# Sink-window attention and two FFNs: a block's first product, tile 5's scores and the first mask

**Profile.** One profiled execution on the slowest core, in us unless ns is written; L12 is line 12 of the kernel. 1 busy time (PEld: TensorE's weight loads), 2 busy tenths in 40 slices (PEclk: granted clock), 3 DMA queues, 4 the chain that ended last, 5 costly groups with the idle time before them and its releaser, 6 DMA issues.

```text
span 638.5 us, 10225 instructions
## 1 busy us (share of the span) xinstructions
PE 618.7 (97%) x3652; PEld 520.0 (81%) x3652; DVE 348.7 (55%) x738; ACT 318.3 (50%) x683; POOL 111.3 (17%) x159
## 2 busy tenths in 40 slices
PE   9979999898999999999999999999999999999997
PEld 5767777677778888887887888999989898989896
DVE  4853444444434455422278356867686767665662
ACT  5763454545544655432344355646464645544432
POOL 3431122222222414115057200000000000000000
PEclk9999999899999999999999999999999999999999
DMA  4622237243421322213088653343444644445301
GB/s 155 230 88 67 83 92 190 77 138 100 119 51 35 100 82 79 89 34 107 1 278 293 212 180 124 120 154 126 147 139 134 207 133 148 138 141 206 118 1 67
DMA packets 25697, 79.52 MB, mean 125 GB/s; under 512 B 3248, under 2 KB 3376, under 8 KB 25648
## 3 DMA queue, kind: packets, MB, share of 16 engines
q1 hardware_dynamic: 25264, 78.80, 38.1%
q10 hardware_dynamic: 384, 0.07, 0.1%
HBM read 70.47 MB, written 8.39 MB: 123 GB/s over the span
## 4 chain that ended last, share of the span: by engine, by line
PE 88%; DVE 6%; issue 3%; ACT 2%; POOL 0%; ACTq 0%; DVEq 0%; POOLq 0%
PE y_ps L1193 21%; PE h_ps L1116 20%; PE y_ps L1137 16%; PE s_ps L1145 8%; PE h_ps L1145 8%; PE t_ps L1145 3%; PE o_ps L1078 3%; PE t_ps L1046 2%; DVE win L787 2%; PE s_ps L1026 1%; PE s_ps L1009 1%; DVE g L798 1%; DVE wout L793 1%; PE y_ps L985 1%; ACT wout L585 1%
## 5 line engine op out<-in xcount | busy, mean ns | idle before, releaser
L1116 PE MATMUL h_ps<-x,win 128*128 128x512 f32 x576 | 147.6, 402 | 10.7 <-DVE win L787 5.6
L1137 PE MATMUL y_ps<-g,wout 128*128 128x512 f32 x576 | 147.5, 396 | 0.6 <-PE o_ps L1078 0.6
L1193 PE MATMUL y_ps<-wout,g 128*128 128x512 f32 x576 | 139.7, 391 | 0.0
L1116 PEld LDWEIGHTS h_ps<-x,win 128*128 128x128 f32 x576 | 106.3, 191 | 34.0 <-DVE win L787 6.9
L1193 PEld LDWEIGHTS y_ps<-wout,g 128*128 128x128 f32 x576 | 104.8, 188 | 20.4 <-issue 0.4
L1137 PEld LDWEIGHTS y_ps<-g,wout 128*128 128x128 f32 x576 | 103.8, 188 | 21.1 <-issue 1.8
L793 DVE TENSOR_TENSOR wout<-w_raw,wout 128x512 fp32r<-128x512 f32 x84 | 58.0, 691 | 58.4 <-ACT wout L585 58.4
L591 ACT ACTIVATE g_f<-h_ps 128x512 f32<-128x512 f32 x48 | 28.6, 597 | 100.4 <-PE h_ps L1116 100.4
L554 ACT ACTIVATE prob<-sm,neg_max 128x260 f32<-128x260 f32 (+1 forms) x96 | 47.0, 491 | 61.6 <-DVE neg_max L744 60.8
L744 DVE CUSTOM_DVE_ANT_0 sm<-s_ps,mask 128x260 f32<-128x260 f32 (+1 forms) x68 | 27.6, 406 | 65.0 <-PE s_ps L1026 50.0
L648 ACT ACTIVATE g_f<-c_sum 128x512 f32<-128x512 f32 x24 | 15.2, 633 | 83.5 <-DVE c_sum L851 83.5
(11 more groups left out here) (130 smaller groups left out, 873.0 us busy)
## 6 DMA issues: line engine op xcount, KB each, us to landing
w_sums<-w_sums SPq DMA_DIRECT2D x32, 640.0 KB, 4.0
w_raw<-w SPq DMA_DIRECT2D x36, 512.0 KB, 3.5
w_raw<-w SPq DMA_DIRECT2D x48, 384.0 KB, 3.0
qk_raw<-qk SPq DMA_DIRECT2D x24, 260.0 KB, 4.9
stage<-w SPq DMA_DIRECT2D x8, 512.0 KB, 5.1
v<-vt SPq DMA_DIRECT2D x12, 256.0 KB, 4.0
y<-qk_raw SPq DMA_DIRECT2D x12, 256.0 KB, 3.9
qk_raw<-qk_first SPq DMA_DIRECT2D x5, 520.0 KB, 3.9
```

The lines of the kernel that those rows point to most:

```text
L1116: ins = mm(h_ps[:, :], win[:, split_slot[split_of[F]], wp, c * P:(c + 1) * P], x[:, xp, c, tokens(F)], start=(c == 0 and wp == HI and xp = ...
L1137: ins = mm(y_ps[d][:, :], wout[:, split_slot[split_of[F]], wp, d * P:(d + 1) * P], g[:, gp, F % 2, :], start=(first and wp == HI and gp == ...
L1193: ins = mm(y_ps[d][:, :], g2[:, q % 2, gp, at, d % 2 * P:(d % 2 + 1) * P], wout[:, slot, wp, :], start=(first and wp == HI and gp == HI), ...
```

**Old kernel.**

| | before |
|---|---|
| three runs, us | 637.7, 640.05, 643.85 |
| profiled execution, us | 640.42, with a span of 638.5 |
| TensorE (PE) busy | 618.7 us, 97% |
| VectorE (DVE) busy | 348.7 us, 55% |
| ScalarE (ACT) busy | 318.3 us, 50% |
| GpSimd (POOL) busy | 111.3 us, 17% |
| mean granted TensorE clock | 0.993 |
| chain that ended last | PE 88%, DVE 6%, issue 3%, ACT 2% |

**Task.**

```python
def _attn_ref(q, k, v, n_sink, window):
    scores = scale * np.matmul(q, k.transpose(0, 1, 3, 2))
    is_sink = pos[None, :] < int(n_sink)
    rel = pos[:, None] - pos[None, :]
    keep = is_sink | ((rel >= 0) & (rel < int(window)))
    scores = np.where(keep, scores, -1000000000.0)
    scores = scores - np.max(scores, axis=-1, keepdims=True)
    a = np.exp(scores)
    a = a / (np.sum(a, axis=-1, keepdims=True) + 1e-09)
    return np.matmul(a, v).astype(np.float32)

def _moe_ref(x, w_in, w_out):
    h = x @ w_in
    return (np.maximum(0.01 * h, h) @ w_out).astype(np.float32)

def _moe2_ref(x, w_in, w_out):
    h = x @ w_in
    return ((h * (1.0 / (1.0 + np.exp(-h)))) @ w_out).astype(np.float32)
```

**Change tried.**

- Block b's first hidden product waits for x in two steps, by which half of the channels it reads, in place of all of it at once. The scaling and split of half tile e = 7, the last that block 0 reads, come at the head of step 18, ahead of that step's other work on VectorE and GpSimd.
- Scores 38 and 39 are issued together ahead of the first hidden product (before: one ahead of it, one behind), so the first output product waits for `s_read` 40, not 38.
- Tile 5 uses split q and k. For this the k of tile 4 is split as well. Plain tiles get a buffer of their own, `qk_plain`, laid over two slots of `win` and a part of `g`; loads into `qk_raw` start at step 12.
- The mask of tile 0 is built first, and the first mask step waits for it alone.

```diff
@@ -37,8 +37,10 @@
...
     NB = TILES // TB
-    PLAIN = TPB
-    assert qk_first.shape[0] == PLAIN and qk.shape[0] == TILES - PLAIN
+    PLAIN = TB + 1
+    RAW = 3
+    SPLIT = PLAIN - 1
+    assert qk_first.shape[0] == PLAIN and qk.shape[0] == TILES - SPLIT
     assert D == 64 and HD == 512 and REP == 4 and window <= P and NS <= P and FT == 16 and TILES == 12 and TPB == 6
@@ -131,7 +133,7 @@
...
     E_EARLY = 2 * TB
-    S_FOUR, S_TWO = 2 * FS - 2, 2 * FS
+    S_FOUR, S_TWO = 2 * FS - 2, 2 * FS + 2
@@ -192,6 +194,10 @@
...
+        (qk_plain,), end = over(one_at + 4 * 4 * 2 * HD, ("qk_plain", [RAW, H // 2, QW], F32))
+        assert end <= one_end
@@ -306,10 +312,19 @@
...
-        split_0 = {4 * T - 2: T for T in range(PLAIN, TILES)}
-        split_1 = {4 * T + (T == PLAIN): T for T in range(PLAIN, TILES)}
-        CONSTS = 2 + 2 + 2 + 2 + 1 + 2
+        splits = [((SPLIT, 0), FS), ((PLAIN, 0), FS), ((SPLIT, 1), FS + 1), ((PLAIN, 1), FS + 2)]
+        for T in range(PLAIN + 1, TILES):
+            splits += [((T, 0), 4 * T - 2), ((T, 1), 4 * T)]
+        order = {tile: c for c, (tile, _) in enumerate(splits)}
+        def split_in(a):
+            return [tile for tile, slot in splits if slot == a]
+        def q_splits(c):
+            return sum(T != SPLIT for (T, _), _ in splits[:max(c, 0)])
+        FIRST_MASK, CONSTS = 4, 4 + 2 + 1 + 2 + 2 + 2 + 2
@@ -325,22 +340,21 @@
...
-                wait(sp, s_written, H * (T - QR + 2) if T >= QR else 0)
-                raw = qk_raw[:, T % QR, :, :]
+                wait(sp, s_written, H * (T - RAW + 2) if T >= RAW else 0)
+                raw = qk_plain[:, T % RAW, :, :]
                 if T == 0:
                     sp.dma_start(raw[:, 0:1, :], qk_first[T, :, 0:1, :]).then_inc(first_loaded, 16)
-                    sp.dma_start(raw[:, 1:, :], qk_first[T, :, 1:, :]).then_inc(plain_loaded[T % QR], 16)
+                    sp.dma_start(raw[:, 1:, :], qk_first[T, :, 1:, :]).then_inc(plain_loaded[T % RAW], 16)
                 else:
-                    sp.dma_start(raw, qk_first[T]).then_inc(plain_loaded[T % QR], 16)
-            def load_qk(T, half):
-                c = 2 * (T - PLAIN) + half
-                if c < QR:
-                    sp.wait_ge(s_written, H * min(PLAIN, PLAIN - QR + c + 2))
+                    sp.dma_start(raw, qk_first[T]).then_inc(plain_loaded[T % RAW], 16)
+            def load_qk(c):
+                (T, half), _ = splits[c]
                 wait(sp, k_ready, c - QR + 1)
-                wait(sp, q_ready, c - QR + 1)
+                wait(sp, q_ready, q_splits(c - QR + 1))
+                part = slice(P if T == SPLIT else 0, QW)
                 for lo in (0, D):
-                    sp.dma_start(qk_raw[lo:lo + D, c % QR, :, :], qk[T - PLAIN, half]).then_inc(
+                    sp.dma_start(qk_raw[lo:lo + D, c % QR, :, part], qk[T - SPLIT, half, :, :, part]).then_inc(
                         qk_loaded[c % QR], 16)
@@ -395,17 +409,14 @@
...
                 T, j = divmod(a, PAIRS)
-                if j == 0 and QR <= T + 1 < PLAIN:
+                if j == 0 and RAW <= T + 1 < PLAIN:
                     load_plain(T + 1)
-                if a == 4 * PLAIN - 4:
-                    load_qk(PLAIN, 0)
-                if a == 4 * PLAIN:
-                    load_qk(PLAIN, 1)
-                    load_qk(PLAIN + 1, 0)
-                if j == 0 and PLAIN <= T < TILES - 1:
-                    load_qk(T + 1, 1)
-                if j == 2 and PLAIN <= T < TILES - 2:
-                    load_qk(T + 2, 0)
+                if a == 3 * PAIRS:
+                    for c in range(QR):
+                        load_qk(c)
+                for c in range(QR, len(splits)):
+                    if a == splits[c - QR][1] + 1:
+                        load_qk(c)
                 if j == 1 and 2 <= T + 1 < TILES:
@@ -460,22 +471,24 @@
...
             def low_qk(T, half):
-                c = 2 * (T - PLAIN) + half
+                c = order[T, half]
                 h0, h1 = half * (H // 2), (half + 1) * (H // 2)
                 at = 0 if T % TPB % 2 == 0 else P
+                size = P if T == SPLIT else P + NS
...
                 wait(pool, k_ready, c)
-                pool.wait_ge(q_high, c + 1)
-                q_low = q_st[D:P, h0:h1, :]
-                nc.gpsimd.tensor_tensor(q_low, qk_raw[D:P, c % QR, :, 0:P], q_low.bitcast(F32),
-                                        ALU.subtract).then_inc(q_ready, 1)
-                pool.wait_ge(q_ready, c + 1)
+                if T != SPLIT:
+                    pool.wait_ge(q_high, q_splits(c + 1))
+                    q_low = q_st[D:P, h0:h1, :]
+                    nc.gpsimd.tensor_tensor(q_low, qk_raw[D:P, c % QR, :, 0:P], q_low.bitcast(F32),
+                                            ALU.subtract).then_inc(q_ready, 1)
+                    pool.wait_ge(q_ready, q_splits(c + 1))
                 pool.wait_ge(k_high, c + 1)
-                nc.gpsimd.tensor_tensor(k_hl[:, 1, h0:h1, at:at + P + NS], qk_raw[:, c % QR, :, P:QW],
-                                        k_hl[:, 0, h0:h1, at:at + P + NS].bitcast(F32),
+                nc.gpsimd.tensor_tensor(k_hl[:, 1, h0:h1, at:at + size], qk_raw[:, c % QR, :, P:P + size],
+                                        k_hl[:, 0, h0:h1, at:at + size].bitcast(F32),
                                         ALU.subtract).then_inc(k_ready, 1)
@@ -492,24 +505,40 @@
...
-            own = [mask[:, 0::2, 0:P], mask[:, 1::2, P + NS:PAN]]
-            const(nc.gpsimd.memset(mask[:, :, :], 0.0))
+            def own_keys(m):
+                return nc.gpsimd.affine_select(out=m, in_=m, pattern=[[0, m.shape[1]], [-1, P]], compare_op=ALU.is_ge,
+                                               fill=LOWEST, base=0, channel_multiplier=1)
+            def in_window(m):
+                return nc.gpsimd.affine_select(out=m, in_=m, pattern=[[0, m.shape[1]], [1, P]], compare_op=ALU.is_gt,
+                                               fill=LOWEST, base=window, channel_multiplier=-1)
+            first = mask[:, 0:1, 0:P]
+            const(nc.gpsimd.memset(mask[:, 0, :], 0.0))
+            pool.wait_ge(const_step, done[0])
+            const(own_keys(first))
+            pool.wait_ge(const_step, done[0])
+            const(in_window(first))
+            pool.wait_ge(const_step, done[0])
+            const(nc.gpsimd.memset(mask[:, 0, 0:NS], 0.0))
+            assert done[0] == FIRST_MASK, done[0]
             const(nc.gpsimd.memset(ident[:, :], 0.0))
+            const(nc.gpsimd.memset(mask[:, 1:4, :], 0.0))
             pool.wait_ge(const_step, done[0])
+            const(nc.gpsimd.affine_select(out=ident[:, :], in_=ident[:, :], pattern=[[-1, P]], compare_op=ALU.not_equal,
+                                          fill=1.0, base=0, channel_multiplier=1))
+            own = [mask[:, 2:3, 0:P], mask[:, 1::2, P + NS:PAN]]
             for m in own:
-                const(nc.gpsimd.affine_select(out=m, in_=m, pattern=[[0, 2], [-1, P]], compare_op=ALU.is_ge,
-                                              fill=LOWEST, base=0, channel_multiplier=1))
+                const(own_keys(m))
             for m in (mask[:, 1::2, 0:P], mask[:, 2:3, P + NS:PAN]):
...
             for m in own:
-                const(nc.gpsimd.affine_select(out=m, in_=m, pattern=[[0, 2], [1, P]], compare_op=ALU.is_gt,
-                                              fill=LOWEST, base=window, channel_multiplier=-1))
-            const(nc.gpsimd.affine_select(out=ident[:, :], in_=ident[:, :], pattern=[[-1, P]], compare_op=ALU.not_equal,
-                                          fill=1.0, base=0, channel_multiplier=1))
+                const(in_window(m))
             pool.wait_ge(const_step, done[0])
-            const(nc.gpsimd.memset(mask[:, 0:2, 0:NS], 0.0))
+            const(nc.gpsimd.memset(mask[:, 1, 0:NS], 0.0))
             const(nc.gpsimd.memset(mask[:, 1, P:P + NS], LOWEST))
@@ -526,16 +555,16 @@
...
             for u in range(LAST):
+                if u == FS - 1:
+                    split_x(scaled_in[u])
                 if u in inverted_in:
...
                     gather_sinks(inverted_in[u])
-                if u in scaled_in:
+                if u in scaled_in and u != FS - 1:
                     split_x(scaled_in[u])
-                if u in split_0:
-                    low_qk(split_0[u], 0)
-                if u in split_1:
-                    low_qk(split_1[u], 1)
+                for T, half in split_in(u):
+                    low_qk(T, half)
             for q in range(FP):
@@ -556,14 +585,16 @@
...
             def high_qk(T, half):
-                c = 2 * (T - PLAIN) + half
+                c = order[T, half]
                 h0, h1 = half * (H // 2), (half + 1) * (H // 2)
...
                 at = 0 if T % TPB % 2 == 0 else P
-                nc.scalar.activation(q_st[:, h0:h1, :], raw[:, :, 0:P], ACT.Copy).then_inc(q_high, 1)
```

(53 more changed lines are left out.)

**After the run.** Run time went down by 0.76%.

The change made the kernel faster by a little under one per cent. Over 20 executions of each, the median went from 638.75 us to 634.15 us, 4.6 us apart; the estimated ratio of the two is 0.9924 with a 95% interval of 0.9909 to 0.9939, which is 4.9 us (3.9 to 5.8).

The account below looks back on a forecast made before the run. TensorE, busy 97% of the span, was taken to bound the kernel. Terms 1.8 + 1.3 + 1.6 + 0.1 - 0.8 = 4.0 us gave 636.0 us, range 631.5 to 640.5.

Parts of the forecast that it names:

- the seam: Between attention and the first products: 1.8 us from an earlier product start and score 39, 1.3 us from the clock.
- tile 5: Its eight heads go from plain to split scores: 1.6 us gained, less 0.8 us for a possible clock drop.
- a possible fall of the clock: Longer waits for the split of win may drop the clock, as in 116 to 122 us: 1.7 us, half counted, 0.8.
- 5 x 0.31: Tile 5: about five of eight scores stand where TensorE is the limit, each 0.71 to 0.40 us: 1.6 us.
- The longer waits: Tile 5's other three scores precede products waiting for VectorE's split of win (0.67 us at 84.97); shorter scores only lengthen that.
- an earlier start of the first product: First block product, at 45.04 us after waiting 1.82 us for GpSimd's split of x, starts 1.1 us earlier.
- The 0.7 us for score 39: Score 39, issued ahead of the first product, leaves the path behind it: 0.7 us.
- The term for the clock: From 45 to 49 us the clock was 0.67; with the gap more than halved it stays up: 1.3 us.
- The first mask: At kernel start: 0.1 us at most, since ScalarE's table load at 5.14 us is released by issue, not VectorE.
- The halved wait for x: In later blocks it removes nothing, since no product waits for x there.

**Why the prediction was right, and where its terms were off.**

The forecast was a gain of 4.0 us, from 640.05 us (three executions) to 636.0 us; measured were 4.9 us (3.9 to 5.8), from 638.75 to 634.15 us (twenty each). The way and the rough size were right. That the sum came so close was in part luck: the forecast gave the seam, the passage from attention alone to the first products, 3.1 us, and it brought 1.04 us in the profiled pair of executions; it gave tile 5 1.6 - 0.8 = 0.8 us, and that brought 2.54 us.

**The main cause is tile 5's scores, which TensorE now finishes sooner.** Tile 5's steps, from the second hidden product to the start of tile 6, took 40.95 us before and 38.41 us after: 2.54 us, about half of the gain (4.9 us by the ratio, 5.3 us in the profiled pair). With the seam's part alone (the last half tile of x scaled and split ahead, scores 38 and 39 together ahead of the first product) and tile 5 left plain the same stretch took 40.98 us, and with tile 5 split but the scores lengthened again by three passes each it took 39.72 us. The forecast had 1.6 us from shorter scores, less 0.8 us for a possible fall of the clock. The mis-sized term is "5 x 0.31", five scores of the eight at 0.31 us each. It took the difference of two busy times, 0.71 and 0.40 us, but the distance between products counts. Around one score of the kernel before:

```profile
68.88 1.63 PE L1116 MATMUL h_ps<-x,win 128*128 128x512 f32 x6
70.44 0.71 PE L1009 MATMUL s_ps<-qk_raw 64*128 64x132 f32 x4
71.08 1.66 PE L1137 MATMUL y_ps<-g,wout 128*128 128x512 f32 x6
```

and around the same score of the changed kernel:

```profile
67.14 1.63 PE L1151 MATMUL h_ps<-x,win 128*128 128x512 f32 x6
68.61 0.40 PE L1060 MATMUL s_ps<-k_hl,q_st 128*128 128x260 f32 x2
68.84 1.53 PE L1172 MATMUL y_ps<-g,wout 128*128 128x512 f32 x6
```

From product to product it is 2.20 us with the plain score and 1.70 with the split one: 0.50 us. The score's own slot falls by 0.41 us (0.64 to 0.23, start to start), and the half product ahead of it leaves 0.09 us sooner. Over eight scores, the 2.54 us that arrived and the 1.66 us by which the waits for win grew make 4.2 us, 0.52 us each. The count of five holds up: 5 x 0.50 is 2.5 us.

**The longer waits came, the fall of the clock behind them did not.** The forecast said that scores ahead of a product that waits for the split of win only lengthen that wait. So it was: 0.67 us became 1.51 at the worst place. The last line is the window with the granted clock as its third number from the end.

```profile
79.94 1.27 POOL L486 TENSOR_TENSOR q_st<-qk_raw,q_st 64x512 fp32r<-64x512 f32 x1 [3.96 <-ACT q_st L596]
79.98 1.78 DVE L822 TENSOR_TENSOR win<-w_raw,win 128x512 fp32r<-128x512 f32 x1
...
81.81 1.65 PE L1151 MATMUL h_ps<-x,win 128*128 128x512 f32 x6 [1.51 <-DVE win L822]
...
80.00:90.00 10.00, 8.49 (x56) 6.81 (x54) 5.60 (x14) 4.50 (x11) 3.27 (x4) 1.00 0.49 129
```

VectorE's split of win takes 1.78 us while GpSimd splits q and k of tile 6, and 0.69 us in the steps in which GpSimd is still; it ends at 81.76, 0.55 us behind GpSimd's split of q (79.94 + 1.27 = 81.21). The Trainium skill (GPSIMD Engine Reference, section 1, Specifications) says that GpSimd shares its SBUF interfaces with VectorE and gets in the way of instructions with two SBUF inputs, which this split is; the two durations agree. The clock, though, stayed at 1.00 from 80 to 90 us in the changed kernel, so the 0.8 us set against it was not lost.

**The seam.** The forecast gave it 1.1 us for an earlier start of the first product, 0.7 us because score 39 leaves the path behind that product, and 1.3 us for a clock that stays up. Only the first of the three came.

The earlier start is borne out: with the seam's part alone the first product began 4.99 us after score 36, the first of the two scores of the step ahead, in place of 6.02, so 1.03 us earlier, behind a wait of 0.86 us for VectorE.

The 0.7 us for score 39 failed. Before, that score stood in a wait for VectorE's psT that TensorE has with or without it:

```profile
49.55 0.40 PE L1060 MATMUL t_ps<-ident,prob_sink 128*128 128x128 f32 x1
49.88 0.71 PE L1009 MATMUL s_ps<-qk_raw 64*128 64x132 f32 x4
50.99 0.66 PE L1046 MATMUL t_ps<-ident,prob 128*128 128x128 f32 x4 [0.40 <-DVE psT L763]
```

and with the seam's part alone, the score moved ahead of the product:

```profile
46.88 0.27 PE L1064 MATMUL t_ps<-ident,prob_sink 128*128 128x128 f32 x1
48.19 0.66 PE L1050 MATMUL t_ps<-ident,prob 128*128 128x128 f32 x4 [1.04 <-DVE psT L765]
```

From the end of the first of these lines to the transposes behind the wait it is 1.04 us in both, so moving the score only turned 0.64 us of work into idle time. From the first product to the second it is 7.84 us before and 6.25 us with the seam's part alone. That difference of 1.6 us comes from the clock: 1.25 us of it lie in the product itself (4.09 us before against 2.84 to the instruction behind it), the rest in the transposes right behind it. The kernel before had a granted clock of 0.67 from 45 to 49 us, while the other execution kept 1.00. At like clock the seam is worth 1.0 us and not 1.8.

The term for the clock failed at the words "with the gap more than halved I expect the clock to stay up". In the profiled execution of the changed kernel the clock fell all the same, earlier, to 0.57 from 39 to 43 us behind an idle gap of 1.48 us that the change does not touch, and cost 12.82 - 11.25 = 1.6 us, as much as the fall before had cost. The gain of the seam in the profiled pair is therefore 1.04 us and not 3.1. With the seam's part alone the whole kernel gained 1.0 us (interval -0.3 to 2.2), in executions of which only 2 of 12 had a mean clock of 0.999 or more; the profiled one, with its seam of 11.24 us, was one of the two. Within the seam, putting x ahead is worth 0.9 us at full clock (12.16 us without it, 11.25 with it), though the medians without it and with it are equal (634.08 and 634.15 us).

**The first mask** was given 0.1 us at most, and the traces show none. VectorE's first step starts earlier, 4.68 us against 4.83 and 4.85 (the changed program waits there only for the first mask, whose last step starts at 2.08 us, and for score 0, which ends at 4.52; the later mask step that its row below names is not one that it waits for), but ScalarE's table load, which stands ahead of the first exponential, does not follow it. With the old mask order (the run of the seam alone):

```profile
0.74 4.20 ACTq L665 DMA_DIRECT2D vs_raw<-vsink  x8
...
4.85 0.29 DVE L746 CUSTOM_DVE_ANT_0 sm<-s_ps,mask 128x128 f32<-128x128 f32 x1 [3.56 <-POOL mask L513]
5.03 1.28 ACT L556 ACT_TABLE_LOAD   x1 [5.03 <-issue]
```

and with the new one (the run with tile 5's scores lengthened):

```profile
0.73 4.39 ACTq L696 DMA_DIRECT2D vs_raw<-vsink  x8
...
4.68 0.29 DVE L779 CUSTOM_DVE_ANT_0 sm<-s_ps,mask 128x128 f32<-128x128 f32 x1 [3.39 <-POOL mask L535]
...
5.22 1.28 ACT L583 ACT_TABLE_LOAD   x1 [5.22 <-issue]
```

Over six executions the load starts between 5.03 and 5.22 us without regard to the mask; ScalarE is issuing its own transfers up to then (4.20 and 4.39 us of them from about 0.74 in these two).

**The halved wait for x** brings nothing either, as the forecast said of the later blocks. In block 0 the split of x ends at 44.45 + 0.73 = 45.18 us, ahead of the product at 45.39, whole or by halves.

**What stays open.** In the profiled pair 1.5 us more were gained after tile 6 began (544.7 to 543.1 us). All of it lies at one place: the two kernels kept step up to the hidden products at 329.69 and 325.91 us, and over the next five products before took 15.15 us (to 344.84) and after 13.60 (to 339.51). Before had a stall there that after has not, and two slower products ahead of it:

```profile
342.03 2.97 PE L1116 MATMUL h_ps<-x,win 128*128 128x512 f32 x12 [0.95 <-ACT g L593]
```

Stalls of 0.35 to 0.61 us appear at 337 to 340 us with the seam's part alone and with the lengthened scores too, and in the three other profiled executions, that of the changed kernel among them, there is none. The lengthened scores keep the changed kernel's program at that place, so it is not the change alone that decides it. No run was made for this.

**What to carry to other kernels.**

Price a matmul that stands between others by the distance from start to start of its neighbours, in the kernel's own timeline, not by its busy row: here 0.50 us against 0.31. Count the slack that eats it as well; of 4.2 us saved on TensorE, 1.7 went into a longer wait for VectorE. Before a matmul is moved off the path, look whether it fills a wait that stays without it: score 39's 0.7 us came back as idle time. And do not book a fall of the clock to the gap ahead of it from one profile: look for other gaps of the same size nearby, and at the mean clock over many executions.

**What the runs showed of the hardware.**

The clock falls in some executions of one and the same kernel and not in others. The kernel before ran 18 times beside the experiments, with mean clocks of 0.993 to 1.0. Low stretches of about 4 us came behind idle gaps of 1.48, 1.7 and 1.8 us, at 0.57 to 0.72 over the window; the same gaps of 1.5 and 1.7 us passed without a fall in other executions (the changed kernel without x ahead has 1.00 from 37 to 53 us and from 114 to 118). The Trainium skill (TensorE: Matmul & The Clock Gate, Part 1) says of the products at a kernel's start that how many of them run cold varies from run to run, since the gate's timing does not start anew with the kernel. That fits what is seen here in mid-kernel: a fall at 39 us in the changed kernel's profile, and none behind the same gap without x ahead or with the lengthened scores, whose programs are the same up to there. No run here shows that this is the reason. What such a fall costs here: from the product at 113.16 us to the one at 129.31 the changed kernel took 16.15 us with a fall, and 14.56 us without one between the same products (113.21 to 127.77) when x was not ahead: 1.6 us.

Eight filler products of 2.05 us in all, in time that was idle anyway, cost nothing that the trace shows (the seam took 11.25 us with them, and 11.24 and 11.27 us in two executions at full clock without them), and with them the mean clock was 0.999 or more six times in six.
